# Routing between two mixtures of experts: expert 0 fixed to slot 0, its weights split ahead, the first gathers issued inside the routing stage

## The diff under test

`route` gives expert 0 at least one slot, so slot 0 always belongs to expert 0 and its weights, which were already loaded ahead, can be split without looking at the table: the first matrix near the end of the dense mixture (ScalarE, then GpSimd), the second inside `route` (ScalarE, then VectorE). The last tile is turned back into a bank of its own. The per-expert running sums are taken before the matmuls, which sum them over the partitions. The maps for tokens and presence are made and multiplied first, in four parts; the maps for the gates go through TensorE in a second pass. The owners of the slots, and with them the release of the weight loads, come after the gather rows. The first two gathers are issued at GpSimd inside `route`. The diff, cut:

```diff
@@ -934,6 +938,10 @@
             with pool.Fori(1, E) as e:
                 low(2 * e, 0)
                 low(2 * e + 1, 1)
+            pool.wait_ge(routed_hi, 1)
+            for k in range(KC):
+                nc.gpsimd.tensor_tensor(mem.w1p[:, 1, 1, k, :], routed_raw[0][:, 1, k, :],
+                                        mem.w1p[:, 1, 0, k, :].bitcast(F32), ALU.subtract)
 
...
+                if first and second and finishes(first) and first[2:] == (B - 1, 0):
+                    act.wait_ge(w_ahead, 32)
+                    nc.scalar.activation(mem.w1p[:, 1, 0, :, :], routed_raw[0][:, 1, :, :], ACT.Copy).then_inc(routed_hi, 1)
...
             blocks(act, step, between, lambda n: None)
-            look(NT - 1)
-            look(NT)
+            act.wait_ge(last_turned, 1)
+            nc.scalar.activation(xT[:, (NT - 1) % 2, :, :], x_back[1], ACT.Copy).then_inc(xt_placed, 1)
+            for t in (NT - 2, NT - 1):
+                act.wait_ge(turned, t + 2)
+                nc.scalar.activation(lg[:, t * E:(t + 1) * E], lg_back[t == NT - 1], ACT.Copy)
...
+            def logits_of(t):
+                pe.wait_ge(xt_placed, t + 1)
+                for k in range(KC):
+                    last = nc.tensor.matmul(lg_back[t == NT - 1], xT[:, t % 2, k, :], wr[:, k, :], start=k == 0, stop=k == KC - 1)
+                return last
+
+            def turn_back(t):
+                pe.wait_ge(y_added, finished(t))
+                if t == NT - 1:
+                    pe.wait_ge(h_lo, FC * (number((E - 1, 1, B - 1, 1)) + 2))
+                for k in range(KC):
+                    last = nc.tensor.transpose(x_back[t == NT - 1][:, k, :], acc[:, t, k * PT:(k + 1) * PT], ident[:, :])
+                return last
...
             blocks(pe, step, lambda e, half: None, beside)
-            look(NT - 1)
-            look(NT)
...
+            turn_back(NT - 1).then_inc(last_turned, 1)
+            logits_of(NT - 2).then_inc(turned, 1)
+            logits_of(NT - 1).then_inc(turned, 1)
...
-    rankb, perb, tabb = banks[0][:, 0:n8], banks[1][:, 0:n8], banks[2][:, 0:MAPS * SLOTS]
+    rankb, totals, rows_of, gates_of = banks[0][:, 0:NT * E], banks[1][:, 0:E], banks[2][:, 0:2 * SLOTS], banks[6][:, 0:2 * SLOTS]
     wide = lambda ap: ap.unsqueeze(2).to_broadcast([PT, NT, E])
...
             load(sp, 0, 0, False)
             load(sp, 1, 1, False)
-            sp.wait_ge(x_out, 16 * B)
...
             nc.gpsimd.iota(e_row[:, :], pattern=[[1, E]], base=0, channel_multiplier=0,
                            allow_small_or_imprecise_dtypes=True)
...
             nc.gpsimd.memset(one[:, :], 1.0)
+            nc.gpsimd.memset(least[:, 1:E], 0.0)
+            nc.gpsimd.memset(least[:, 0:1], float(PT))
             nc.gpsimd.iota(token[:, :], pattern=[[PT, NT]], base=0, channel_multiplier=1,
                            allow_small_or_imprecise_dtypes=True).then_inc(numbers, 1)
+            pool.wait_ge(x_out, 16 * B)
+            pool.wait_ge(gathered, 1)
+            nc.gpsimd.tensor_copy(mem.now_in[:, :], gather[:, 0:2]).then_inc(index_set, 1)
+            pool.wait_ge(index_set, 1)
+            for i in range(2):
+                nc.gpsimd.indirect_dma_start(
+                    out=mem.xg[:, i, :], out_offset=None, in_=x_dram[:, :],
+                    in_offset=bass.IndirectOffsetOnAxis(ap=mem.now_in[:, i:i + 1], axis=0)).then_inc(x_in[i], 16)
 
         @block.tensor
         def _(pe):
 
             pe.wait_ge(pick_ready, 1)
-            picked = pick[:, :, :].rearrange("p t e -> p (t e)")
-            nc.tensor.matmul(rankb, tri[:, :], picked, start=True, stop=True)
-            nc.tensor.matmul(perb, ones[:, :], picked, start=True, stop=True).then_inc(ranked, 1)
+            flat = lambda ap: ap[:, :, :].rearrange("p t e -> p (t e)")
+            nc.tensor.matmul(totals, ones[:, :], upto[:, NT - 1, :], start=True, stop=True)
+            nc.tensor.matmul(rankb, ones[:, :], flat(upto), start=True, stop=False)
+            nc.tensor.matmul(rankb, tri[:, :], flat(pick), start=False, stop=True).then_inc(ranked, 1)
             for t in range(NT):
-                if t % HALF == 0:
-                    pe.wait_ge(maps_ready, t // HALF + 1)
-                last = nc.tensor.matmul(tabb, at_row[:, t, :], at_tile[:, t, :, :].rearrange("p a s -> p (a s)"),
+                if t % PART == 0:
+                    pe.wait_ge(maps_ready, t // PART + 1)
+                last = nc.tensor.matmul(rows_of, at_row[:, t, :], at_tile[:, t, TOKEN:TAKEN + 1, :].rearrange("p a s -> p (a s)"),
                                         start=t == 0, stop=t == NT - 1)
-            last.then_inc(table_done, 1)
+            last.then_inc(rows_done, 1)
+            pe.wait_ge(gates_ready, 1)
+            for t in range(NT):
+                nc.tensor.matmul(gates_of, at_row[:, t, :], at_tile[:, t, GATE_HI:GATE_LO + 1, :].rearrange("p a s -> p (a s)"),
+                                 start=t == 0, stop=t == NT - 1)
 
         @block.scalar
         def _(act):
             act.wait_ge(exp_done, 1)
             nc.scalar.activation(ex[:, :, :], ex[:, :, :], ACT.Exp).then_inc(exp_done, 1)
-            act.wait_ge(w_in[0][0], 16)
-            nc.scalar.activation(mem.w1p[:, 1, 0, :, :], mem.raw1[:, 1, :, :], ACT.Copy).then_inc(w1_hi, 1)
+            act.wait_ge(x_out, 16 * B)
+            nc.scalar.activation(mem.w2p[:, 1, 0, :, :], mem.raw2[:, 1, :, :], ACT.Copy).then_inc(w2_hi, 1)
 
         @block.vector
         def _(dve):
@@ -1227,9 +1265,12 @@
             e_wide = e_row[:, :].unsqueeze(1).to_broadcast([PT, NT, E])
             link(v.scalar_tensor_tensor(out=rank[:, :, :], in0=e_wide, scalar=-float(E), in1=pick[:, :, :],
                                         op0=ALU.add, op1=ALU.mult))
-            link(v.tensor_reduce(top[:, :], rank[:, :, :], AX.X, ALU.min))
-            v.scalar_tensor_tensor(out=pick[:, :, :], in0=e_wide, scalar=-float(E), in1=wide(top[:, :]),
-                                   op0=ALU.add, op1=ALU.is_equal).then_inc(pick_ready, 1)
+            link(v.tensor_reduce(low[:, :], rank[:, :, :], AX.X, ALU.min))
+            link(v.scalar_tensor_tensor(out=pick[:, :, :], in0=e_wide, scalar=-float(E), in1=wide(low[:, :]),
+                                        op0=ALU.add, op1=ALU.is_equal))
+            for e in range(E):
+                last = v.tensor_tensor_scan(upto[:, :, e], one[:, :], pick[:, :, e], 0.0, ALU.mult, ALU.add)
+            last.then_inc(pick_ready, 1)
 
...
@@ -1237,19 +1278,39 @@
             link(v.reciprocal(den[:, :], den[:, :]))
             link(v.tensor_copy(gate_hi[:, :], den[:, :]))
             v.tensor_tensor(gate_lo[:, :], den[:, :], gate_hi[:, :].bitcast(F32), ALU.subtract)
+
             dve.wait_ge(ranked, 1)
-            link(v.tensor_copy(per[:, :, :], perb.rearrange("p (t e) -> p e t", e=E)))
-            for e in range(E):
-                last = v.tensor_tensor_scan(upto[:, e, :], one[:, :], per[:, e, :], 0.0, ALU.mult, ALU.add)
-            link(last)
-
-            link(v.tensor_scalar(tiles[:, :], upto[:, :, NT - 1], float(PT - 1), None, ALU.add))
+            link(v.scalar_tensor_tensor(out=tiles[:, :], in0=totals, scalar=float(PT - 1), in1=least[:, :],
+                                        op0=ALU.add, op1=ALU.max))
             link(v.tensor_copy(tiles_i[:, :], tiles[:, :]))
             link(v.tensor_scalar(tiles_i[:, :], tiles_i[:, :], 7, None, ALU.arith_shift_right))
             link(v.tensor_copy(tiles[:, :], tiles_i[:, :]))
             link(v.tensor_tensor_scan(end[:, :], one[:, 0:E], tiles[:, :], 0.0, ALU.mult, ALU.add))
             link(v.tensor_tensor(begin[:, :], end[:, :], tiles[:, :], ALU.subtract))
-            link(v.tensor_scalar(begin[:, :], begin[:, :], float(PT), None, ALU.mult))
+            link(v.scalar_tensor_tensor(out=rank[:, :, :], in0=begin[:, :].unsqueeze(1).to_broadcast([PT, NT, E]),
+                                        scalar=float(PT), in1=rankb.rearrange("p (t e) -> p t e", e=E),
+                                        op0=ALU.mult, op1=ALU.add))
+            link(v.tensor_tensor(rank[:, :, :], rank[:, :, :], pick[:, :, :], ALU.mult))
+            link(v.tensor_reduce(slot[:, :], rank[:, :, :], AX.X, ALU.add))
+            link(v.tensor_scalar(slot[:, :], slot[:, :], -1.0, None, ALU.add))
+            link(v.tensor_copy(slot_i[:, :], slot[:, :]))
+            v.tensor_scalar(place_i[:, 0, :], slot_i[:, :], 7, None, ALU.arith_shift_right)
+            link(v.tensor_scalar(place_i[:, 1, :], slot_i[:, :], PT - 1, None, ALU.bitwise_and))
+            link(v.tensor_copy(place[:, :, :], place_i[:, :, :]))
+            taken = at_tile[:, :, TAKEN, :]
+            link(v.tensor_tensor(taken, iota_row[:, 0:SLOTS].unsqueeze(1).to_broadcast([PT, NT, SLOTS]),
+                                 by_slot(place[:, 0, :]), ALU.is_equal))
+            v.tensor_tensor(at_tile[:, :, TOKEN, :], taken.bitcast(F32), by_slot(token[:, :]), ALU.mult)
```

(113 more changed lines are left out.)

61 lines of the change are left out of this document (32 added, 29 removed).

## The program it belongs to

```python
# x: 3072 x 384, from the attention stage; E = 8, F = 1024
x = _moe_ref(x, w_gate, w1, w2)          # every token through every expert

def _moe2_ref(x, w_gate, w1, w2):
    logits = x @ w_gate
    expert_idx = np.argmax(logits, axis=1)
    logits_shift = logits - logits.max(-1, keepdims=True)
    probs = np.exp(logits_shift)
    probs /= probs.sum(-1, keepdims=True) + 1e-09
    gate_w = probs[np.arange(N), expert_idx]
    for e in range(E):
        mask = expert_idx == e
        h = np.maximum(x[mask] @ w1[e], 0.0)
        out[mask] = gate_w[mask, None] * (h @ w2[e])
```

## Where the time went without the edit

| what | value |
|---|---|
| time, median of 3 runs | 2468.29 us (2463.71 to 2468.54) |
| time of the profiled execution | 2468.14 us |
| its span, from the first to the last instruction | 2466.4 us |
| PE busy | 2248.1 us (91%) |
| DVE busy | 1105.8 us (45%) |
| ACT busy | 764.2 us (31%) |
| POOL busy | 185.3 us (8%) |
| mean granted clock of TensorE | 0.960 |

### One profiled run, no edit

How to read it: one execution, slowest core, us unless ns; L and a number is a source line. 1 busy time by engine, 2 the same in 40 slices (tenths; PEclk the granted TensorE clock), 3 DMA queues, 4 the chain that set the end, 5 groups by cost and what they waited for, 6 DMA issues and landing times. The chain is left out here.

```text
span 2466.4 us, 40372 instructions
## 1 busy us (share of the span) xinstructions
PE 2248.1 (91%) x13726; PEld 2161.7 (88%) x13727; DVE 1105.8 (45%) x2266; ACT 764.2 (31%) x1362; POOL 185.3 (8%) x176
## 2 busy tenths in 40 slices
PE   0387988899999999999999999999999999499998
PEld 0265767899999999999999999999999999378897
DVE  6799997644433333333333333333333322554432
ACT  5688885411122111121211212112211122344432
POOL 0000000001011010110110101101001000022221
PEclk9988778899999999999999999999999999699999
DMA  3022211100000000000000000000000011334210
GB/s 130 33 69 79 83 55 57 38 26 26 0 26 26 0 26 0 26 26 0 26 0 26 26 0 26 26 0 26 0 26 26 0 46 39 131 136 143 84 40 20
DMA packets 44716, 96.79 MB, mean 39 GB/s; under 512 B 4101, under 2 KB 26651, under 8 KB 44640
## 3 DMA queue, kind: packets, MB, share of 16 engines
q1 hardware_dynamic: 40672, 84.97, 10.0%
q0 software_dynamic: 3968, 10.82, 1.3%
HBM read 161.83 MB, written 10.81 MB: 70 GB/s over the span
## 5 line engine op out<-in xcount | busy, mean ns | idle before, releaser
L1073 PE MATMUL bank<-x_parts,w_hi 128*128 (+1 forms) x3072 | 783.6, 335 | 0.8 <-DVEq L984 0.8
L953 ACT ACTIVATE h_hi<-bank 128x384 fp32r<-128x384 f32 x512 | 250.0, 491 | 1245.1 <-PE bank L1073 1245.0
L1073 PEld LDWEIGHTS bank<-x_parts,w_hi 128*128 128x128 f32 x3072 | 554.1, 188 | 1.1 <-DVEq L984 0.9
L1025 DVE SCALAR_TENSOR_TENSOR h_lo<-bank,h_hi 128x384 fp32r<-128x384 f32 x512 | 283.9, 557 | 571.9 <-ACT h_hi L953 571.9
L1073 PE MATMUL bank<-x_parts,w_lo 128*128 (+1 forms) x1536 | 513.8, 335 | 0.0
L1087 PE MATMUL bank<-w_hi,h_hi 128*128 128x384 f32 x1536 | 513.3, 334 | 0.0
L1087 PE MATMUL bank<-w_hi,h_lo 128*128 128x384 f32 x1536 | 513.1, 334 | 0.0
L1087 PE MATMUL bank<-w_lo,h_hi 128*128 128x384 f32 x1536 | 513.0, 334 | 0.0
L1045 DVE SCALAR_TENSOR_TENSOR mixed<-bank,gate,mixed 128x384 f32 (+1 forms) x336 | 207.5, 618 | 442.5 <-PE bank L1087 442.5
L1073 PEld LDWEIGHTS bank<-x_parts,w_lo 128*128 128x128 f32 x1536 | 288.9, 188 | 0.0
L1087 PEld LDWEIGHTS bank<-w_hi,h_hi 128*128 128x128 f32 x1536 | 288.3, 188 | 0.0
(11 more groups left out here) (203 smaller groups left out, 1896.1 us busy)
## 6 DMA issues: line engine op xcount, KB each, us to landing
routed_w_raw<-in_moe_w SPq DMA_DIRECT2D x64, 1536.0 KB, 6.7
w_raw<-in_moe_w SPq DMA_DIRECT2D x32, 768.0 KB, 6.0
q_k<-in_qk SPq DMA_DIRECT2D x24, 512.0 KB, 3.6
nus_normalised_and_decay<-in_a SPq DMA_DIRECT2D x20, 528.0 KB, 4.9
v_rows<-in_v SPq DMA_DIRECT2D x24, 192.0 KB, 2.3
mixed_rows<-mixed SPq DMA_DIRECT2D x4, 1152.0 KB, 4.6
nus_normalised_and_decay<-in_a SPq DMA_DIRECT2D x4, 432.0 KB, 4.5
routed_x<-mixed_rows,gather_now POOLq DMA_INDIRECT x31, 3.2
```

The lines of the kernel that those rows point to most:

```text
L953: nc.scalar.activation(h_parts[par][0][:, c, :], h_bank[c], ACT.Relu).then_inc(h_hi, 1)
L1025: nc.vector.scalar_tensor_tensor(out=h_parts[par][1][:, c, :], in0=h_bank[c], scalar=0.0, in1=h_parts[par][0][:, c, :].bitcast(F32), op0=A ...
L1073: last = nc.tensor.matmul(h_bank[c].rearrange("p (u s) -> p u s", u=SUB), w1_parts[half][w][:, k, c * PT:(c + 1) * PT], mem.x[:, bass.ds(b ...
```

## On the chip

The edit saved 0.52% of the run time.

The changed kernel took 2458.99 us (median of 8 runs, 2454.94 to 2463.5), the kernel before 2469.2 us beside it (8 runs, 2463.71 to 2476.99). The ratio is 0.9948, with a 95% interval of 0.9935 to 0.9961: faster by 0.5%, clear of noise. The medians differ by 10.2 us, and the ratio times 2469.2 us makes 12.8 us (9.6 to 16.0). The profiled execution of the changed kernel took 2459.31 us.

What follows compares the result with a forecast made beforehand. TensorE bounds both mixtures but nearly stands still between them, during a chain of small operations. About 8 us saved at the first transposes and 2 us more make 10 in all: 2458.5 us, range 2451 to 2465.

Steps and rivals of the forecast that it cites:

- The chain to the gather rows: In the routing block: gather rows about 7 us earlier from the block's start, and that start about 1.2 us earlier.
- TensorE's pass over the table: In the routing block's chain: half of the second table pass, 2.82 us before, would be taken out.
- Issuing inside the block saves another 1 us.: First gathers issued within the routing block: another 1 us saved, so the rows land some 9 us earlier.
- SyncE ends the block last, leaving about 8 us.: End of routing block: fetch flags follow the gather rows, SyncE probably finishes last, about 8 us left at the first transposes.
- Slot 1's late weights: Routed mixture: slot 1's own weights, issued about 8 us later, may hold its first matmuls by 1 us.
- The second matrix's early split.: Slot 0's second matrix needs no split there (3.36 us on VectorE), TensorE's slot 1 wait; with late weights, 2 us more gained.
- The split inside the dense mixture hides beside TensorE.: Dense mixture: the split placed there should hide beside TensorE's work; no size given.
- The rival, slot 1's load landing 10 us too late.: Slots 1 and 2: load shares DMA engines with gathers, TensorE waits, 2474 us; chance of slower by over 0.2% 0.04.

## Review

### Why the prediction was right, and which of its terms were off

The prediction was 2458.5 us, the measured median 2458.99 us. The sum held, and most of its terms did, but one was credited to the wrong part of the change and another was too small. That the time was met within 0.5 us is partly luck: the forecast was 10 us saved, the medians differ by 10.2 us, but the ratio makes 12.8 us and the two traces, from the dense mixture's last addition to the end, 14.1 us.

**The main cause.** The first gathers are issued inside the routing block and wait no longer for its end, and at the same time the chain of small operations ahead of them, which ends with the gather rows (the numbers of the tokens that each slot reads), is shorter. Neither alone moves the start of the routed mixture much. With the gathers issued after the block but all else changed, the first transposes of the routed mixture started 38.09 us after VectorE's last addition of the dense mixture, against 37.82 us in the kernel before; with the early issue alone put into the kernel before they started at 35.16 us; with both they started at 30.23 us. That is 7.6 us, of which 5.2 us (7.6 less 2.7 plus 0.3) belong to neither part by itself. The times point the same way: those two kernels' ratios to before were 0.998 and 0.999, the second not clear of noise, and the whole change's is 0.9948. The second cause is that slot 0's second weight matrix is split early: with that alone put back, the kernel took 2463.36 us.

**The chain to the gather rows, forecast 7 us shorter.** It is 6.15 us shorter (16.9 against 23.05 us, from the routing block's start). The chain that works out the slots' owners is out of it, as forecast. TensorE's pass over the table was not cut to half: 24 narrow matmuls of 62 columns took 5.33 us, 0.22 us each, against 2.82 us for 12 of 124 columns, 0.235 us each. What the maps in four parts gave is an earlier start: from the last addition, the first table matmul came at 15.10 us instead of 21.67, with the rest of the shorter chain in that. The block began 1.8 us earlier, not 1.2.

**"Issuing inside the block saves another 1 us."** This step, which priced the early issue as a small term of its own, was wrong in its reason. The wait between the gather rows and the issue fell by 1.5 us, but the issue inside the block is what makes the shorter chain count at all. The owners, the flags and SyncE's loads now come after the gather rows, so the block ends no earlier than before: with the gathers behind it, the first was issued at 31.18 us, against 31.07 us in the kernel before. The prediction added the two terms as if they were independent. I had the fact in hand that refutes it, the late loads of SyncE, and used it only as a deduction.

**SyncE ends the block last, leaving about 8 us.** Right, with 7.6 us. With SyncE's always skipped load for slot 0 taken out, its real load, for slot 1, was issued 2.4 us earlier and the transposes came 2.3 us earlier.

**Slot 1's late weights, forecast to take back 1 us.** Of the 7.7 us that slot 0 was ahead, slot 1 kept 6.2 us, so 1.5 us were given back. Slot 1's load was issued 8.5 us later than before, and ScalarE waited 3.47 us for it. That made TensorE's wait ahead of slot 1's matmuls 1.1 us longer (1.62 against 0.51 us); the other 0.4 us is clock, in slot 0's matmuls (6.59 against 6.22 us). With the flags that release the load worked out ahead of the maps, ScalarE's wait was gone, but the gather rows came 2.6 us later and slot 1 started 1.5 us later still. This doesn't show that the change's order is the better one: 0.65 us of the 1.5 us are clock, and the first gather's issue ran into VectorE's split there and took 3.69 us instead of 1.19.

**The second matrix's early split.** The prediction counted 2 us more for it after taking off the 1 us that slot 1 gives back, so 3 us by itself. This term was too small. With this split alone put back, the end came 4.2 us later in the trace and 4.4 us in the median. Slot 2 of the changed kernel started 4.9 us further ahead than slot 1 did. In the kernel before, TensorE had waited 3.12 us in that place, and the 24 matmuls behind the wait took 6.00 us instead of 4.41, at a mean granted clock of 0.72: part of the stretch ran at 1.2 GHz and not at 2.4. The prediction priced the wait and not what the clock does after it. In the kernel before with the early issue the same wait was 3.02 us and the matmuls took 5.99 us. But the early split alone isn't the whole 4.9 us: with it put back, a wait of 1.97 us came back there with 4.50 us behind it, and slot 2 lost only 2.3 us. The rest of the 4.2 us came at slot 3, where TensorE waited 2.91 us instead of 0.43 and the matmuls behind took 5.96 us.

**The split inside the dense mixture hides beside TensorE.** Right: from its first matmul to VectorE's last addition the dense mixture took 1622.6 us before (2097.21 less 474.58) and 1622.5 us after.

**The rival, slot 1's load landing 10 us too late.** This was the prediction's strongest way to end slower. It was the right place to look, but the wait that it made for TensorE was small, 1.1 us, because the load was 8.5 us later and had had slack before: in the kernel before, ScalarE's split of these weights waited for no DMA.

**The rest.** From the last addition to the end the two traces differ by 14.1 us, and 11.1 us of that is reached at slot 2. The remaining 3 us are mostly clock: slot 5's first matmuls took 5.98 us before and 4.45 us in the changed kernel, and the last slot's second matmuls 6.03 and 4.43 us, behind a wait of 2.1 us in both. No run here ties these to a part of the change, and the same wait of 2.1 us ahead of the last slot's matmuls was followed by 6.0 us in three of the eight kernels and by 4.4 to 4.5 us in five. Ahead of the addition the profiled execution of the changed kernel was 5.3 us longer. That is hardly the change: the kernel before with nothing but the early gathers, whose attention stage is the old one, began its dense mixture at 479.66 us, the changed kernel at 480.01 us, and the kernel before at 474.58 us in its own profile. The mean granted clock from 100 to 200 us was 0.74, 0.74 and 0.85 in these three. So the 14.1 us of the traces and the 10.2 us of the medians don't contradict each other.

### What to carry to other kernels

When a chain ends in a transfer that stands behind a barrier, look at who reaches the barrier last: shortening the chain is worth nothing until the transfer is issued ahead of the barrier, and the two savings must be priced together. The Trainium skill has the first half of this on its page "DMA: Bandwidth & Descriptors", in the section "Rules for kernel authors" (issue the transfer early, compute, wait late); this case agrees, with 7.6 us against 2.7 us and nothing. And what was moved behind the urgent result is late itself, so look at its next reader: here slot 1's late weights took 1.1 us back, and a load whose flag is always off still cost 2.3 us because SyncE had to issue it.

### What the runs showed of the hardware

A wait can cost TensorE more than its length, and which one does isn't told by its length alone. In slot 1 of the kernel before, 24 matmuls behind a wait of 3.12 us took 6.00 us, and 5.99 us behind one of 3.02 us in the kernel with the early issue alone; in the changed kernel, with no wait, they took 4.41 us. Behind slot 0, the eight traces have 19 waits of 1.85 us or more ahead of such a group of 18 or 24 matmuls. The five of 2.91 to 3.12 us were all followed by a slow group (5.96 to 7.16 us). Of the fourteen of 1.85 to 2.55 us, five were (5.98 to 6.03 us) and nine were not (4.36 to 4.50 us).

After the long stretch between the mixtures, slot 0's 18 matmuls took 5.9 to 7.2 us in the eight kernels, against 4.36 to 4.46 us for the same group at the full clock. The granted clock of the changed kernel, by stretches with TensorE's instructions alone (busy us, count, granted clock, DMA share, GB/s):

```profile
core 0: us, PE busy (x), PEclk, DMA share, GB/s
2109.30:2111.40 2.10, 2.07 (x6) 0.50 0.00 0
...
2120.00:2122.90 2.90, 2.90 (x15) 0.50 0.00 0
2122.90:2128.00 5.10, 5.10 (x25) 0.50 0.26 73
...
2134.90:2138.00 3.10, 3.03 (x7) 0.50 1.03 404
2138.00:2141.60 3.60, 3.60 (x14) 0.77 1.06 352
2145.00:2149.40 4.40, 4.39 (x19) 1.00 0.78 229
```

Clock 0.50 is 1.2 GHz. TensorE was at it in the routing block's small matmuls, through both passes of 5.3 us over the table, and into slot 0.

At that clock the small matmuls of the table cost nearly the same with 62 columns (0.22 us) as with 124 (0.235 us), and the weight loads beside them, which ran back to back, are the likely reason. From the timeline of the changed kernel:

```profile
2117.58 5.19 PEld L1241 LDWEIGHTS bank<-at_tile,at_row 128*128 128x128 f32 x24 [6.71 <-DVE at_row L1306]
```

That is 0.216 us for each load of 128 columns, and the matmuls kept its pace. By the Trainium skill, page "TensorE: Matmul & The Clock Gate", section "LDWEIGHTS (loading the stationary operand)", a load takes its columns divided by 1.2 GHz whatever the rows, which would make 0.107 us for 128 columns (an estimate by that page). The measured load takes twice that, so for these operands the measurement decides.

Three gathers were issued slowly, each beside a split on VectorE. In the eight traces an issue took about 1 us (0.95 to 1.2 us) but for three, which took 3.58, 3.69 and 4.10 us. These three began 0.1 to 0.7 us into a split of 3.4 us on VectorE and ended 0.9 to 1.1 us behind its end; the issues that began before a split, or within 0.05 us of its start, kept their 1 us. That is what one would see if GpSimd had to wait for the split's end, but no run was made to separate this from another cause. From the kernel before with the early issue alone:

```profile
2174.60 3.36 DVE L1497 TENSOR_TENSOR routed_w<-routed_w_raw,routed_w  x1 [0.20 <-issue]
...
2174.72 4.10 POOL L1411 DMA_INDIRECT routed_x<-mixed_rows,gather_now  x1 [0.81 <-POOL gather_now L1408]
```

In the changed kernel the second of the early gathers was issued 0.44 us ahead of such a split and took 0.95 us, so a small move of the gathers decides whether they meet it.
